# The first two weight slabs of a three-stage kernel: loaded by SyncE behind the last tile's loads instead of by ScalarE in mid-attention, with GpSimd taking part of their split

## The diff under test

Slabs 0 and 1 are no longer issued by ScalarE at tiles 5 and 7 but by SyncE at tiles 8 and 9, behind the loads of the last tile. Their split moves to the last tile and behind it: ScalarE makes `w_hi` of slab 0 at tile 11 and of slab 1 after the last `copy_rows`; VectorE makes the first half of slab 0's `w_lo` and GpSimd the second half, announced by a semaphore of its own (`pool_split`); slab 1's `w_lo` is made by VectorE in four quarters behind `x_lo`. Three things come with it: GpSimd clears banks 5 to 13 of `y_sorted` instead of ScalarE, GpSimd makes the `w_lo` of slab 0 of the second block (which VectorE did behind `plan_blocks`), and in the first block the split of slab 2 stands two steps later in the order of ScalarE and VectorE.

```diff
@@ SyncE
                     load_kv(t + 3)
+                if t in (NT - 4, NT - 3):
+                    load_slab(t - NT + 4)
@@ SyncE, load_next
                     sp.wait_ge(split_done, RING * i + j + 1)
+                    if isinstance(i, int) and j == 0:
+                        sp.wait_ge(pool_split, 1)
@@ GpSimd, between the two last scatters, and behind the second gather
             scatter(NT - 2)
+
+            pool.wait_ge(first_hi, 2)
+            nc.gpsimd.tensor_tensor(w_lo[:, 0, SLAB // 2:SLAB], stage[:, 0, SLAB // 2:SLAB],
+                                    w_hi[:, 0, SLAB // 2:SLAB].bitcast(F32), ALU.subtract).then_inc(pool_split, 1)
             scatter(NT - 1)
...
             gather()
+
+            pool.wait_ge(y_ready, NT)
+            pool.wait_ge(state_ready, to_state(NT - 1))
+            pool.wait_ge(v_scaled, NT)
+            nc.gpsimd.memset(y_sorted[:, 5 * BANK:14 * BANK], 0.0).then_inc(y_cleared, 1)
+
+            pool.wait_ge(hi_done, 3)
+            pool.wait_ge(split_done, RING)
+            nc.gpsimd.tensor_tensor(w_lo[:, 0, :], stage[:, 0, :], w_hi[:, 0, :].bitcast(F32), ALU.subtract
+                                    ).then_inc(split_done, 1)
             pool.wait_ge(blocks_ready, 1)
@@ ScalarE
+            def first_half(n):
+
+                j, half = n // 2, slice(n % 2 * SLAB // 2, (n % 2 + 1) * SLAB // 2)
+                act.wait_ge(slab_landed[j], 16)
+                nc.scalar.activation(w_hi[:, j, half], stage[:, j, half], ACT.Copy).then_inc(first_hi, 1)
...
-                if t in (5, 7):
-                    load_slab((5, 7).index(t))
                 if t:
                     copy_rows(t - 1)
                 if t and t + 1 < NT and chunk(t + 1):
                     scale_q(t + 1)
-                if t in (7, 8, 10, 11):
-
-                    n = (7, 8, 10, 11).index(t)
-                    j, half = n // 2, slice(n % 2 * SLAB // 2, (n % 2 + 1) * SLAB // 2)
-                    act.wait_ge(slab_landed[j], 16)
-                    nc.scalar.activation(w_hi[:, j, half], stage[:, j, half], ACT.Copy).then_inc(first_hi, 1)
-
-                if t >= NT - 2:
+                if t == NT - 1:
+                    first_half(0)
+                    first_half(1)
+
+                if t == NT - 2:
                     act.wait_ge(v_scaled, NT - 2)
-                    clear(2 * (t - NT + 2), 2 * (t - NT + 2) + 2)
+                    clear(0, 2)
             copy_rows(NT - 1)
-            clear(4, 8)
-            act.wait_ge(y_ready, NT)
-            act.wait_ge(state_ready, to_state(NT - 1))
-            act.wait_ge(v_scaled, NT)
-            clear(8, 12)
+            first_half(2)
+            first_half(3)
+            clear(2, 4)
+            clear(4, 5)
             for b in range(2):
                 act.wait_ge(xt_ready, b + 1)
                 nc.scalar.activation(x_hi[:, 2 * b:2 * b + 2, 0:BLOCK], ps_late[:, b], ACT.Copy).then_inc(xt_hi_done, 1)
-            clear(12, 14)
@@ ScalarE, moe_block
-                    if f == 0:
+                    if f == (2 if isinstance(i, int) and i == 0 else 0):
                         fill(2)
@@ VectorE, attention
-                if t in (8, 9, 10):
-                    split_first(t - 8)
...
-            split_first(3)
+            split_first(0)
             choose(NT - 1)
-            split_first(4)
+            split_first(1)
             rank_tile(NT - 1)
...
-            for n in (5, 6, 7):
+            for n in (4, 5, 6, 7):
                 split_first(n)
@@ VectorE, moe_block
-                    if f in (1, 3):
+                    halves = (3, 5) if isinstance(i, int) and i == 0 else (1, 3)
+                    if f in halves:
...
-                split_lo(0, RING * i + RING + 1)
+                if not (isinstance(i, int) and i == 0):
+                    split_lo(0, RING * i + RING + 1)
...
                 split_x(i + 2)
+                if isinstance(i, int) and i == 0:
+
+                    dve.wait_ge(split_done, RING + 1)
                 split_lo(1, RING * i + RING + 2)
@@ TensorE, moe_block
                         pe.wait_ge(split_done, RING * i + f // 4 + 1)
+                        if one_by_one and f == 0:
+                            pe.wait_ge(pool_split, 1)
```

More of the change, by code:

```diff
@@ L285, in build @@
         split_done = sem("split_done")
+        pool_split = sem("pool_split")
         table_zero = sem("table_zero")
@@ L573, in copy_rows @@
                 nc.scalar.activation(x_rows[:, i, :], ps_rows, ACT.Copy).then_inc(rows_copied, 1)
-            def load_slab(j):
-                act.dma_start(stage[:, j, :], slabs[j * P:(j + 1) * P, :]).then_inc(slab_landed[j], 16)
             def split_hi(j):
@@ L765, in split_first @@
                                                ALU.subtract)
-                if n % 4 == 3:
+                if n in (1, 7):
                     done.then_inc(split_done, 1)
@@ L927, in keep_result @@
                 def keep_result(j):
-                    dve.wait_ge(y_cleared, 6)
+                    dve.wait_ge(y_cleared, 5)
                     dve.wait_ge(result_ready, 2 * i + j + 1)
@@ L945, in moe_block @@
                         hidden_lo(f - 1)
-                    if f in (1, 3):
-                        half = slice(f // 2 * SLAB // 2, (f // 2 + 1) * SLAB // 2)
+                    halves = (3, 5) if isinstance(i, int) and i == 0 else (1, 3)
+                    if f in halves:
+                        n = halves.index(f)
+                        half = slice(n * SLAB // 2, (n + 1) * SLAB // 2)
                         dve.wait_ge(hi_done, RING * i + 1)
@@ L950, in moe_block @@
                                                        w_hi[:, 2, half].bitcast(F32), ALU.subtract)
-                        if f == 3:
+                        if n == 1:
                             done.then_inc(split_done, 1)
```

## The program it belongs to

```python
# attention with decay: B=2, H=8, S=768, D=64
for t in range(S):
    state = gamma[None, :, None, None] * state + np.einsum('bhd,bhe->bhde', k[:, :, t], v[:, :, t])
    y[:, :, t] = scale * np.einsum('bhd,bhde->bhe', q[:, :, t], state)
x = y.transpose(0, 2, 1, 3).reshape(1536, 512)

# mixture of experts: 8 experts, 512 -> 1024 -> 512, each token to its best expert,
# at most `capacity` tokens for each expert, in the tokens' order
logits = x @ w_gate
expert_idx = np.argmax(logits, axis=1)
gate_w = probs[np.arange(N), expert_idx]
h = np.maximum(np.einsum('ecd,edf->ecf', disp, w1), 0.0)
y = np.einsum('ecf,efd->ecd', h, w2)
out[i] = gate_w[i] * y[expert_idx[i], pos[i]]      # 0 for a token that was not kept

# a last layer, 512 -> 2048 -> 512
h = np.maximum(x @ w_in, 0.0)
return (h * h @ w_out).astype(np.float32)
```

## The kernel as it stood

| | us |
|---|---|
| median of 3 runs | 523.25 |
| lowest, highest run | 520.77, 526.05 |
| the profiled execution's own time | 526.76 |
| its span in the profile | 524.9 |

### Profiler output for the unedited kernel

One profiled execution on the slowest core, in us unless ns is written; L12 is line 12 of the kernel. 1 busy time (PEld: TensorE's weight loads), 2 busy tenths in 40 slices (PEclk: granted clock), 3 DMA queues, 4 the chain that ended last, 5 costly groups with the idle time before them and its releaser, 6 DMA issues.

```text
span 524.9 us, 8855 instructions
## 1 busy us (share of the span) xinstructions
PE 500.5 (95%) x3149; PEld 436.5 (83%) x3149; DVE 280.5 (53%) x522; ACT 266.4 (51%) x428; POOL 140.7 (27%) x123
## 2 busy tenths in 40 slices
PE   7996988989999999999999999999999999999993
PEld 6885877987999999999888888888888888888882
DVE  3674675888788778877663233434334235342111
ACT  3544585566667677577563353454434337333211
POOL 1432540220220110580142121352212235122212
PEclk9998799999999999999999999999999999999997
DMA  8999729495674764877642322226223223100002
GB/s 282 268 253 306 218 56 277 141 333 187 250 258 163 269 240 151 264 238 156 242 169 102 132 81 80 93 72 235 80 80 109 99 111 95 65 0 0 0 1 80
DMA packets 21751, 81.82 MB, mean 156 GB/s; under 512 B 7776, under 2 KB 8032, under 8 KB 14560
## 3 DMA queue, kind: packets, MB, share of 16 engines
q1 hardware_dynamic: 17408, 72.64, 41.2%
q0 software_dynamic: 4032, 6.78, 3.9%
q10 hardware_dynamic: 288, 2.10, 1.4%
HBM read 75.13 MB, written 6.36 MB: 155 GB/s over the span
## 4 chain that ended last, share of the span: by engine, by line
PE 79%; DMA 8%; DVE 5%; ACT 3%; issue 2%; POOL 1%; SPq 1%; DVEq 0%; POOLq 0%; ACTq 0%
PE ps L324 49%; PE ps L344 15%; PE ps L346 7%; DMA y_sorted<-tiles_in 3%; ACT w_hi L579 2%; DMA stage<-slabs 2%; PE ps L1071 2%; PE ps L1088 2%; PE ps L1079 1%; DVE w_lo L757 1%; DMA cap_i<-capacity 1%; DMA slot_rows<-x_all,row_block 1%; DVE relu L918 1%; PE ps L1115 1%; DVE w_lo L949 1%
## 5 line engine op out<-in xcount | busy, mean ns | idle before, releaser
L324 PE MATMUL ps<-w_hi,h_split 128*128 128x512 f32 x384 | 125.0, 389 | 0.0
L757 DVE TENSOR_TENSOR w_lo<-stage,w_hi 128x2048 fp32r<-128x2048 f32 x46 | 104.8, 2289 | 33.6 <-ACT w_hi L579 33.6
L324 PE MATMUL ps<-x_split,w_hi 128*128 128x512 f32 x384 | 118.3, 389 | 0.7 <-DVE x_split L979 0.7
L531 POOL TENSOR_TENSOR square<-relu 128x512 f32<-128x512 f32 x48 | 64.2, 1338 | 190.2 <-ACT relu L724 189.9
L579 ACT ACTIVATE w_hi<-stage 128x2048 fp32r<-128x2048 f32 x54 | 102.2, 1907 | 18.4 <-PE ps L324 11.8
L1028 DVE TENSOR_TENSOR h_split<-square,h_split 128x512 fp32r<-128x512 f32 x48 | 33.2, 692 | 134.4 <-POOL square L531 134.4
L724 ACT ACTIVATE relu<-ps 128x512 f32<-128x512 f32 x48 | 28.6, 596 | 130.3 <-PE ps L324 130.3
L324 PEld LDWEIGHTS ps<-x_split,w_hi 128*128 128x128 f32 x384 | 72.0, 188 | 15.9 <-DVE x_split L979 1.0
L324 PEld LDWEIGHTS ps<-w_hi,h_split 128*128 128x128 f32 x384 | 72.0, 188 | 14.9
L344 PE MATMUL ps<-x_split,w_hi 128*128 128x440 f32 x256 | 80.2, 373 | 3.3 <-DVE x_split L902 1.4
L344 PE MATMUL ps<-h_split,w_hi 128*128 128x440 f32 x256 | 81.2, 375 | 1.8 <-DVE h_split L923 1.2
(11 more groups left out here) (138 smaller groups left out, 525.1 us busy)
## 6 DMA issues: line engine op xcount, KB each, us to landing
stage<-slabs SPq DMA_DIRECT2D x54, 1024.0 KB, 4.8
y_sorted<-tiles_in SPq DMA_DIRECT2D x21, 512.0 KB, 9.2
x_all<-x_rows SPq DMA_DIRECT2D x12, 256.0 KB, 6.8
stage<-slabs ACTq DMA_DIRECT2D x2, 1024.0 KB, 12.6
y_sorted<-tiles_in SPq DMA_DIRECT2D x4, 256.0 KB, 5.5
cst<-consts SPq DMA_DIRECT2D x1, 549.0 KB, 6.3
slot_rows<-x_all,row_block POOLq DMA_INDIRECT x16, 5.6
row_next<-slot_token SPq DMA_DIRECT2D x14, 0.5 KB, 2.6
```

What stands on the lines that cost most here:

```text
L324: done = nc.tensor.matmul(out_ap, w[a], x[b], start=first and n == 0, stop=last and n == 2)
L531: nc.gpsimd.tensor_tensor(square[:, f % 2, :], relu[:, f % 2, :], relu[:, f % 2, :], ALU.mult).then_inc(f_square, 1)
L757: nc.vector.tensor_tensor(w_lo[:, j, :], stage[:, j, :], w_hi[:, j, :].bitcast(F32), ALU.subtract).then_inc(split_done, 1)
```

## Expected

Attention was taken as bound by TensorE until tile 7, then by DMA. Regaining 7.6 us of stall less 0.5 took the profiled 526.76 us to 519.7 and the median to 516.2; it settled at 517.6 us, range 513 to 521.5.

## Timing with the edit

Change in run time: +0.81%.

| | before | changed |
|---|---|---|
| median of 11 runs, us | 523.25 | 527.86 |
| lowest, highest, us | 520.77, 526.05 | 526.48, 532.18 |
| ratio, 95% interval | | 1.0081 (1.0061 to 1.0100) |
| the profiled execution's own time | 526.76 | 527.86 |
| its span | 524.9 | 526.0 |

What follows compares the result with a forecast made beforehand.

Steps and rivals of the forecast that it cites:

- The two slabs take 7.4 us of DMA from a stretch in which attention is bound by DMA; without them the last scores come at 62.3 us.: Attention, 25 to 60 us: slabs take 21.1% of DMA time, 7.4 of 35 us; undisturbed tile 11 scores end at 62.3.
- The stall was 7.6 us.: Attention from tile 8: tile 11 scores ended at 69.9 us instead of 62.3, so 7.6 us lost, lowered clock included.
- Everything behind attention hangs on the last tile's indices and moves up with them.: Behind attention: row indices, gather, slab 2 and a second-block slab landing before 105.08 us all move 7.6 us earlier.
- The lowered clock goes with the stall.: TensorE in attention: the lowered clock behind the stall is included in the 7.6 us lost and regained.
- GpSimd's whole slab costs 4.2 us and fits before a later landing; the half slab costs 0.5.: GpSimd: whole slab, about 4.2 us behind clearing, fits before the 105.08 us landing; last scatter slips 0.5 behind half slab.
- The later place of slab 2 is worth 0.: Later split of slab 2 removes a ScalarE block until 87.11 us, but slack ends at the later landing: 0 us.
- The rival named ahead of the result: GpSimd's clearing and split at twice the estimate hold VectorE and TensorE some 5 us per block: about 529 us, chance 0.06.
- the slabs would land too late for the first block: First block: the other way to a slower end, slabs 0 and 1 landing too late; about 529 us, chance 0.06.

## Afterwards

### Why the prediction was wrong

It forecast 517.6 us, a gain of 1.1%; the kernel took 527.86, a ratio to the kernel before of 1.0081 (1.0061 to 1.0100).

**The main cause** of the slower time, as far as the runs take it apart, is that GpSimd was given the split of the second block's first slab. In the trace it held a VectorE operation of 0.31 us for 4.35 us. With this split alone put back on VectorE the kernel took 524.41 us, ratio 1.0042 (1.0021 to 1.0063), and the first block was 1.9 us shorter. That is 0.0039 of the 0.0081, about 2.0 of 4.2 us, and clear of noise. With the half slab off GpSimd as well it took 524.84 us, ratio 1.0025 (0.9997 to 1.0052); these further 0.0017 are within the intervals, and in the changed kernel's trace the half slab ran from 73.74 to 76.09 us, while VectorE was idle until 75.39. Against the forecast a second thing counts for more: of the 10.3 us between 517.6 and 527.86, 5.7 are a gain that the moved loads were to bring and that no timed run shows.

Step by step:

- *The two slabs take 7.4 us of DMA from a stretch in which attention is bound by DMA; without them the last scores come at 62.3 us.* Right for the profiled execution: they ended at 62.7. Over seven traces with the loads moved they ended between 62.4 and 66.2 us.
- *The stall was 7.6 us.* Mis-sized. That was the stall of one execution, of 526.76 us, slower than all eleven timed ones. A second profile of the kernel before, of 523.21 us, had its last scores at 65.0 us instead of 69.9. The relief of a usual execution is 65.0 - 62.7 = 2.3 us. The prediction said that the median run's stall was probably smaller, and yet took the same 7.1 us (7.6 less 0.5) off the median of 523.25 for its 516.2; the 517.6 that it settled on still counts 5.7 us of gain.
- *Everything behind attention hangs on the last tile's indices and moves up with them.* This step failed, and it decided what the moved loads were worth. The first gather has a second condition, the stores of the rows, and a third party in its way, the slabs. The store of tile 9 took 9.7 us to land instead of 4.1, so the gather started 5.8 us after its indices began to be written instead of 1.0. With the stores on another queue the store still took 9.8 us. With the slabs issued behind the store it took 3.9, and then the gather took 9.32 us instead of 5.42 and its rows landed at 77.2 us, against 76.65: the wait only moved. The Trainium skill, page "DMA: Bandwidth & Descriptors", section "Issuing engines are not separate DMA queues", says that DMAs of all issuing engines run on the same 16 DMA engines and interleave; the store on ScalarE's queue agrees, 9.8 us against 9.7.
- *The lowered clock goes with the stall.* In attention the granted clock was 1.00 from 40 to 66 us, but it was 1.00 there in the second profile of the kernel before too, so a usual execution had nothing to win by it. And it came back behind the new waits: TensorE was busy for 2.96 of the 6 us from 66 us on, and the granted clock of the next 6 us was 0.50. From the landed rows to the first product it took 4.91 us instead of 3.28, so the clock cost 1.6 us there in this trace. A run in which TensorE did extra products through the wait kept the clock at 1.00, but the extra products ended 1.7 us after the rows had landed, so that the first product came 4.9 us behind the landing all the same, and the ratio moved only from 1.0025 to 1.0019. What the clock costs in timed runs stays open.
- *GpSimd's whole slab costs 4.2 us and fits before a later landing; the half slab costs 0.5.* The duration was nearly right, 4.61 us. That it would cost only GpSimd's time was wrong: it took VectorE's time too. In the trace the hold is selective. Beside GpSimd's split a reduction with one input took its usual 0.30 us, and the next operation, with two inputs in SBUF, lasted to the end of the split. Beside GpSimd's clearing of 3.98 us VectorE's own split of a slab took its usual 2.29. The Trainium skill, page "SBUF — State Buffer", section "Who interferes with whom", states this rule: an operation of VectorE with two SBUF inputs contends with a GpSimd instruction that reads SBUF, not with one that only writes it, and the loser blocks for the whole instruction. The trace agrees, 4.35 us beside the split and 2.29 beside the clearing.
- *The later place of slab 2 is worth 0.* No run changed it alone. With no split on GpSimd the first block took 23.9 us from its first product to the second block's, and 24.4 and 24.9 in the two profiles of the kernel before, so the later place, the clearing that left ScalarE, or both gave 0.5 to 1.0 us in the trace.

Put together, by the trace of before near its median and the changed one: row indices 2.3 us earlier, gathered rows 4.1 us later relative to them, 1.6 us more to the first product, 0.9 us more for the first block (1.9 for GpSimd's slab, less 1.0 that is not taken apart): 4.3 us, beside 4.6 by the medians. These are terms of two single traces, and timed runs do not bear out the part of the moved loads: without any split on GpSimd the kernel had the ratio 1.0025 (0.9997 to 1.0052) with the loads moved and 1.0017 (0.9990 to 1.0044) with them back at tiles 5 and 7. So relief and payment cancel within 1 to 2 us, and the rest of the loss, 0.0025 with an interval that touches zero, stays unassigned.

The rival named ahead of the result was that the clearing and the split on GpSimd would run at twice the estimate and hold VectorE and TensorE in both blocks. Its hold of VectorE came true, and its form did not: the split ran for 4.61 us, near the estimate, and held VectorE once, in the first block. That the slabs would land too late for the first block did not happen: no product of that block waited for slabs 0 and 1.

### What to carry to other kernels

A profile is one execution. Before a stall read in it is priced, its own time is to be held against the timed runs; if it stands outside them, so may the stall.

Transfers moved out of a crowded stretch are to be followed to where they go. What else has to land there, small stores and gathers above all, has to be listed with every condition it waits for, and another queue does not give it way.

Before work goes to an idle GpSimd, VectorE's operations of that time are to be looked through, those with two SBUF inputs first: beside the clearing they ran as usual here, beside the split one of them was held. What the clearing costs in time was not measured alone.

Products that only keep the clock up must end before the data lands. Here they ended 1.7 us after it and took what the clock gave.

### What the runs showed of the hardware that was not expected

A store of 256 KB, issued while 2 MB of slabs were in the DMA engines, took 9.7 us on the same queue and 9.8 on another; ahead of the slabs it took 3.9. In the kernel before, at its second profile, the store of tile 7, issued at 50.64 us beside tile loads, took 9.7 us as well, and there the gather did not wait for it. A gather took 9.32 us beside the slabs and 5.42 behind them.

With the loads back at tiles 5 and 7 GpSimd's half slab fell on `pick`, an operation of VectorE in the routing: a `tensor_scalar` of 8 columns with one SBUF tensor and a scalar from SBUF. It was held as well, 2.52 us instead of 0.23.

In the changed kernel half of the clock was granted in 72 to 78 us, after a stretch of 6 us in which TensorE had been busy for 2.96 us. In the kernel before, a stretch of 6 us with 3.81 us busy (72 to 78 us, of the second profile) left the clock at 1.00.
